# Moving three pieces of a VectorE step in front of the sum of g

## The chip, the cores and the metric

The kernel runs on one core of a Trainium2 chip. Its time is device microseconds of one launch. VectorE is called DVE here, ScalarE ACT, TensorE PE, GpSimd POOL and SyncE SP; each takes its instructions in the order in which they were written for it, and they wait for each other through counting semaphores.

## What is computed

Three stages follow each other: a linear attention with a decaying state, a dense layer pair with a clamped square between, and a layer of 8 experts of which each token takes one.

```python
for t in range(S):                          # S = 768; B, H, D = 4, 8, 48
    cur = einsum('bhd,bhe->bhde', u * k[t], v[t])
    y[t] = einsum('bhd,bhde->bhe', r[t], state + cur)
    state = w * state + einsum('bhd,bhe->bhde', k[t], v[t])
h = x @ w_in                                # x = y as (3072, 384); w_in 384 x 2048
g = where(h >= 1, h, where(h <= -1, 0, (h + 1) ** 2 / 4))
x = g @ w_out                               # 2048 x 384
...                                         # expert of each token, h = relu(x @ w1[e]), out = gate * (h @ w2[e])
```

## The kernel before

**Chunks and slots.** The 3072 tokens of the dense pair are six chunks of 512 (`c`), and in each chunk the 2048 hidden columns are 16 slots of 128 (`f`, the loops at lines 624, 880 and 1180). For a slot, PE makes h in nine matmuls (L1192, three row blocks by three products of rounded halves), and two slots later multiplies g down in nine more (L1174). In between, DVE and ACT make g out of h:

- DVE clamps h into `mid` (L890), ACT makes `above`, the part of h over 1 (L633), and squares `mid` (L634);
- DVE adds the two: this is **the sum of g** (L902, semaphore `g_sum`);
- ACT rounds g (L640, `g_hi`), and DVE subtracts what was rounded off (L877, `g_low`), one slot later, right behind the clamp of the next slot.

**Attention steps.** The attention of the next chunk is made between these slots, in 20 steps `it` = 4 to 23 of 128 positions of one batch, one for every four slots of chunks 0 to 4. What a step does in its four slots:

- Second slot (`f % 4 == 1`), PE: `half_updates` (L1010, products of k and v by halves of 64 positions) and `half_score` (L1024), behind h of that slot.
- Second slot, DVE: `causal` (L757), two predicated copies that put the scores under the mask into `sc_half`; `add_update(it, 0)` (L780), which makes `half_state`, the state after half the step; `scale_k(it + 1)` (L721), the next step's k times a table of powers into `ks`; `add_update(it, 1)` (L780), which makes `sum_t`, the state after the step; and `scale_r(it + 1)` (L714).
- Third slot (`f % 4 == 2`), PE, behind h of that slot: `turn_k(it + 1)` (L947, four transposes of `ks`, waits for L721), then `half_ys(it)` (L1050 to L1068, waits for the masked copies, `half_state` and `sum_t`), then `turn_r(it + 1)` (L947 on `rs`, waits in line 972 for ACT's copy of the turned k), then the down product of two slots before.
- Third slot, ACT: `turned_k(it + 1)` (L544), the copy of the turned k out of PSUM, is the first thing of the slot, ahead of that slot's L633, L634 and L640; `turned_r` (L539) comes behind them.

So PE's order in a third slot is h, turn k, y, turn r, down. ACT's order from a second slot into a third one is L633, L634, L640 (it waits for the sum of g), then whatever hangs on that slot, then L544.

**What hangs on a slot.** In chunk 0 the weights are still being split into rounded halves: ACT rounds a piece of `w_out` and one of `w_in` (L534, L530) behind L640 in slots 1, 3, 5, 7, 9 and 11, in slot 13 a piece of `w_out` alone, and DVE subtracts the halves (L814, L819) in even slots. In slot 1 of chunks 1 to 5, ACT copies the chunk before out of PSUM (`x_rows`, L620, three copies) and issues its store (L622) behind L640. In slot 12 of chunk 2, DVE also finds the expert of the first chunk (`lead_first`, L333 to L340).

**What sets the order.** Nothing is scheduled by a tool: each engine's order is the order of the calls in its function, `vector` (line 664), `scalar` (527) and `tensor` (943). The waits sit in front of the instruction that needs them; a waiting instruction holds up all that is behind it on its engine.

Of the kernel before, what the change touches and what calls it, by code (L numbers as in the profile page):

```python
# [7 lines left out]
ALU = mybir.AluOpType  # L8
# [118 lines left out]
def stage_ab(nc, stack, consts, r, k, v, w, u, w_in, w_out, emb, tau, xT_dram):  # L127
# [11 lines left out]
    NM, NG = 3, 3  # L139
# [19 lines left out]
    def here(name, shape, dt=FP32):  # L159
        n = 4  # L160
        for s in shape[1:]:
            n *= s
        t = nc.alloc_sbuf_tensor_at(name, shape, dt, offset=base + used[0])
        used[0] += (n + 31) // 32 * 32
        assert used[0] <= room
        return t
# [19 lines left out]
    mid = here("mid", [P, NM, CT])  # L186
    above = here("above", [P, 2, CT])
# [45 lines left out]
    def set_at(name, at, banks):  # L233
# [37 lines left out]
               g_sum=NF1, g_hi=NF1, g_lo=NF1, g_used=NF1, x_ready=KD - 1, x_out=KD, x_sq=KD, sq_sum=KD - 1)  # L271
# [4 lines left out]
    def wait(eng, name, step, n=None):  # L276

        per = PER.get(name, 1)
        value = step * per + (per if n is None else n)
        if value > 0:  # L280
            eng.wait_ge(S[name], value)

    def raises(ins, name):
        ins.then_inc(S[name], 1)

    def tile_set(it):
        return first[it] if it < B else set_a
# [67 lines left out]
    def rk_here(eng, it):  # L355
        if it < B:
            eng.wait_ge(first_loaded[it], 32)
        else:
            eng.wait_ge(rk_loaded[it % B], it // B * 32)
# [304 lines left out]
    def vector(dve, x):  # L664
# [23 lines left out]
        def emb_squares():  # L688
            dve.wait_ge(emb_loaded, 48)
            e_link(dve.tensor_tensor(e_sq, e_sb, e_sb, ALU.mult))  # L690
            e_link(dve.tensor_reduce(e_ss[:, :], e_sq, AX.X, ALU.add))
# [18 lines left out]
        def scale_r(it):  # L710
            a = tile_set(it)
            rk_here(dve, it)
            wait(dve, "rt_done", 1 if it == B else it - 1)
            raises(dve.tensor_tensor(a.rs[:, :, 0:D], rkv[:, it % B, 0], tab_r[:, :, :], ALU.mult), "r_scaled")  # L714

        def scale_k(it):
            a = tile_set(it)
            rk_here(dve, it)
            wait(dve, "u_done", 1 if it == B else it - 1)
            wait(dve, "kt_done", 1 if it == B else it - 1)  # L720
            raises(dve.tensor_tensor(a.ks[:, :, 0:D], rkv[:, it % B, 1], tab_k[:, :, :], ALU.mult), "scaled")  # L721
# [17 lines left out]
        def own_weight(it):  # L739
            wait(dve, "q_ready", it - 1)  # L740
            own_products(dve, it, ruk)

        def own_sum(it):
            wait(dve, "ruk_done", it)
            diagonal_here(dve, it - B)
            src = first_ruk[it] if it < B else ruk
            raises(dve.tensor_reduce(q[:, it % B], src[:, :, :], AX.X, ALU.add), "q_ready")  # L747

        def causal(it):

            a = tile_set(it)
            diagonal_here(dve, it)
            for odd in range(2):
                wait(dve, "sc_done", it, odd + 1 if it < B else 2)
                given = mask if it < B else half_mask
                src = a.banks[odd][:, :].rearrange("p (h t) -> p h t", h=NPAIR) if it < B else half_scores(odd)
                raises(dve.copy_predicated(sc_tile(it)[:, odd::2, :], given[:, :, :].bitcast(INT32), src), "masked")  # L757

        def next_state(it):

            n, b, a = it // B, it % B, tile_set(it)
            step = w_step[:, :, :].rearrange("p q e -> p (q e)")
            if n == 0:
                dve.wait_ge(stepped, 1)
                wait(dve, "u_done", it)
                raises(dve.tensor_tensor(state[:, b], state_bank(it)[:, 0:HD], step, ALU.mult), "stated")
                return
            wait(dve, "summed", it - B)
            wait(dve, "y_done", it)
            raises(dve.tensor_tensor(state[:, b], sum_t[:, :], step, ALU.mult), "stated")  # L770

        def add_update(it, half):

            dst, src = (half_state, state[:, it % B]) if half == 0 else (sum_t, half_state)
            wait(dve, "u_done", it)
            wait(dve, "sc_done", it)
            if half:
                wait(dve, "halved", it - B)
            for odd in range(2):
                last = dve.tensor_tensor(own_block(dst[:, :], odd), half_update(half, odd), own_block(src[:, :], odd), ALU.add)  # L780
            raises(last, ("halved", "summed")[half])

        def rows_low(it):
            c, b, a = it // B, it % B, tile_set(it)
            cols = slice(b * P, (b + 1) * P)
            wait(dve, "x_hi", it)
            if it < B:
                last = dve.tensor_tensor(x0T[:, c % 2, 1, :, cols], a.banks[1][:, 0:HD].rearrange("p (k t) -> p k t", k=KD),  # L788
                                         x0T[:, c % 2, 0, :, cols].bitcast(FP32), ALU.subtract)
            else:  # L790
                for half in range(2):
                    at = b * P + half * HT
                    last = dve.tensor_tensor(x0T[:, c % 2, 1, :, at:at + HT], half_y(half),
                                             x0T[:, c % 2, 0, :, at:at + HT].bitcast(FP32), ALU.subtract)
            raises(last, "x_lo")
# [78 lines left out]
        def g_low(c, f):  # L874
            wait(dve, "g_hi", c, f + 1)
            at = c * NF1 + f
            raises(dve.tensor_tensor(g_p[:, at % NG, 1], mid[:, at % NM], g_p[:, at % NG, 0].bitcast(FP32),  # L877
                                     ALU.subtract), "g_lo")

        for c in range(NC):  # L880
            attn = c < NC - 1
            for f in range(NF1):
                it = (c + 1) * B + f // 4
                at = c * NF1 + f
                if attn and f % 4 == 3:
                    rows_low(it)
                    if it < LAST:
                        next_state(it)
                wait(dve, "h_done", c, f + 1)
                raises(dve.tensor_scalar(mid[:, at % NM], h_ps[f % 2][:, :], -1.0, 1.0, ALU.max, ALU.min), "clamped")  # L890
                if f:
                    g_low(c, f - 1)
                elif c:
                    g_low(c - 1, NF1 - 1)
                if c == 0 and f == 0:
                    own_sum(B)
                    scale_k(B)
                    next_state(1)
                    next_state(2)
                    next_state(3)  # L900
                wait(dve, "squared", c, f + 1)
                raises(dve.tensor_tensor(mid[:, at % NM], mid[:, at % NM], above[:, f % 2], ALU.add), "g_sum")  # L902
                if attn and f % 4 == 1:
                    if it == B:
                        dve.wait_ge(halves_filled, 5)
                    causal(it)
                    add_update(it, 0)
                    if it + 1 < NTILE:
                        scale_k(it + 1)
                    if it < LAST:  # L910
                        add_update(it, 1)
                    if it + 1 < NTILE:
                        scale_r(it + 1)
                if attn and f % 4 == 3 and it + 1 < NTILE:
                    if it + 1 in OWN_DVE:
                        own_weight(it + 1)
                    own_sum(it + 1)
                if c == 0 and f % 2 == 0:
                    if f < NF1 - 2:
                        win_low(f // 2 + 1)  # L920
                    wout_low(f // 2)
                if c == 0 and f == 5:
                    emb_squares()
                if c == 0 and f == 9:
                    emb_norms()
                if c == 0 and f == 13:
                    emb_rows()
                if c == 1 and f == 0:
                    emb_turned()
                if c and f in (4, 6):  # L930
                    sum_squares(c - 1, f // 2 - 1)
                if c and f == L_SLOT:
                    logits_t(c - 1)
                if c and f == L_SLOT + 1:
                    logits_out(c - 1)
                if c == 2 and f == LEAD_AT:
                    lead_first()
                if c == NC - 1:
                    x.vector_ahead(dve, f)
# [1162 lines left out]
```

## Time and profile before

| | us |
|---|---|
| median of 3 runs | 731.38 (730.85 to 731.61) |
| the profiled execution, its own time | 728.37 |
| its span, first to last instruction | 726.6 |
| PE busy in it | 705.8 (97%) |
| DVE busy | 416.6 (57%) |
| ACT busy | 311.9 (43%) |
| POOL busy | 104.3 (14%) |

The span is the stretch that the trace covers; the 1.8 us between it and the execution's own time lie around it. The profiled execution is 3.0 us under the median of the runs without a profile. Busy time is summed over an engine's instructions. The granted clock of PE is full in every slice of the span. Chunk 0 is about 26 to 112 us, chunks 1 to 4 end near 440 us, and the experts begin after 510 us.

### The profile page before, as it was taken

The numbers are of one execution on the slowest core, as the hardware profiler recorded it, in microseconds if no ns is written. First come the engines' busy times: TensorE is split into PE (matmuls) and PEld (weight loads), VectorE is DVE, ScalarE is ACT, GpSimd is POOL, SyncE is SP. The second block draws the span as 40 slices with busy tenths as digits, with TensorE's granted clock in tenths as the row PEclk, the third lists the DMA queues.
The fourth block names the chain that finished last, engine by engine and source line by source line (L and its number), as shares of the span: only waits on it lengthen the run. The fifth ranks groups of instructions, "written<-read, shape, count | busy, mean of one in ns | idle before, by whom it ended". The sixth has DMA issues, their size and how long they took to land.

```text
span 726.6 us, 16588 instructions
## 1 busy us (share of the span) xinstructions
PE 705.8 (97%) x6835; PEld 592.7 (82%) x6836; DVE 416.6 (57%) x776; ACT 311.9 (43%) x560; POOL 104.3 (14%) x153
## 2 busy tenths in 40 slices
PE   6999999999999999999999999999999999999997
PEld 5777778888888878888888788888789989998986
DVE  6988877666667676666667544566373232323222
ACT  4566665544454445544455344655522112112120
POOL 7400022222112222220122200000230000000000
PEclk9999999999999999999999999999999999999999
DMA  9895111211121011211010000321302020202111
GB/s 159 206 213 112 35 33 45 57 34 35 34 78 34 9 27 34 78 35 33 13 46 2 2 2 1 131 87 44 135 1 87 1 87 1 87 0 87 36 51 47
DMA packets 88338, 40.67 MB, mean 56 GB/s; under 512 B 77112, under 2 KB 84928, under 8 KB 88256
## 3 DMA queue, kind: packets, MB, share of 16 engines
q1 hardware_dynamic: 86400, 34.61, 19.6%
q10 hardware_dynamic: 1856, 4.93, 1.9%
q8 instruction: 56, 0.92, 0.5%
q14 instruction: 26, 0.21, 0.1%
HBM read 30.10 MB, written 9.44 MB: 54 GB/s over the span
## 4 chain that ended last, share of the span: by engine, by line
PE 85%; DVE 6%; issue 3%; ACT 3%; SPq 3%; DMA 0%; DVEq 0%
PE x_ps L1174 24%; PE h_ps L1192 23%; PE a_ps L1870 14%; PE h_ps L1884 7%; PE x_ps L1884 7%; PE l_ps L947 2%; PE a_ps L1050 1%; ACT mid L634 1%; PE a_ps L1010 1%; PE a_ps L1024 1%; DVE mid L890 1%; PE a_ps L1068 1%; PE a_ps L1061 1%; DVE mid L902 1%; SPq L399 1%
## 5 line engine op out<-in xcount | busy, mean ns | idle before, releaser
L1174 PE MATMUL x_ps<-g_p,wout_hi 128*128 128x512 f32 x576 | 182.8, 398 | 0.8 <-issue 0.7
L1192 PE MATMUL h_ps<-x0T,win_hi 128*128 128x512 f32 x576 | 178.3, 391 | 0.8 <-DVE x0T L788 0.8
L1192 PEld LDWEIGHTS h_ps<-x0T,win_hi 128*128 128x128 f32 x576 | 107.5, 188 | 23.5 <-DVE x0T L788 0.9
L1174 PEld LDWEIGHTS x_ps<-g_p,wout_hi 128*128 128x128 f32 x576 | 104.6, 188 | 22.5 <-issue 1.4
L633 ACT ACTIVATE above<-h_ps,minus_one 128x512 f32<-128x512 f32 x96 | 66.1, 688 | 119.0 <-DVE mid L890 118.5
L1174 PE MATMUL x_ps<-g_p,wout_lo 128*128 128x512 f32 x288 | 112.6, 391 | 0.0
L1192 PE MATMUL h_ps<-x0T,win_lo 128*128 128x512 f32 x288 | 112.2, 390 | 0.0
L902 DVE TENSOR_TENSOR mid<-mid,above 128x512 f32<-128x512 f32 x96 | 71.9, 749 | 69.1 <-ACT mid L634 69.1
L1870 PE MATMUL a_ps<-x0T,w_p 128*128 128x512 f32 x432 | 107.6, 395 | 0.6 <-issue 0.6
L2013 DVE SCALAR_TENSOR_TENSOR g_p<-a_ps,g_p 128x512 fp32r<-128x512 f32 x48 | 33.2, 692 | 129.8 <-ACT g_p L1797 126.8
L890 DVE TENSOR_SCALAR mid<-h_ps 128x512 f32<-128x512 f32 x96 | 66.3, 691 | 70.9 <-PE h_ps L1192 70.2
L1797 ACT ACTIVATE g_p<-a_ps 128x512 fp32r<-128x512 f32 x48 | 28.8, 600 | 158.5 <-PE a_ps L1870 153.3
L1870 PEld LDWEIGHTS a_ps<-x0T,w_p 128*128 128x128 f32 x432 | 80.4, 188 | 16.9 <-issue 1.0
L640 ACT ACTIVATE g_p<-mid 128x512 fp32r<-128x512 f32 x96 | 60.9, 634 | 77.4 <-DVE mid L902 77.4
L877 DVE TENSOR_TENSOR g_p<-mid,g_p 128x512 fp32r<-128x512 f32 x96 | 72.8, 758 | 0.0
L634 ACT ACTIVATE mid<-mid,half_col 128x512 f32<-128x512 f32 x96 | 68.4, 713 | 0.0
L1174 PEld LDWEIGHTS x_ps<-g_p,wout_lo 128*128 128x128 f32 x288 | 54.1, 188 | 12.7 <-issue 1.0
L1192 PEld LDWEIGHTS h_ps<-x0T,win_lo 128*128 128x128 f32 x288 | 54.0, 188 | 11.4
L1884 PE MATMUL h_ps<-w_p,g_p 128*128 128x384 f32 x288 | 58.5, 338 | 0.0
L1884 PE MATMUL x_ps<-w_p,g_p 128*128 128x384 f32 x288 | 58.3, 338 | 0.0
L484 POOL TENSOR_TENSOR sc_half<-half_ident,q 128x512 f32<-128x512 f32 x17 | 17.8, 1046 | 262.1 <-DVE q L747 262.1
L1884 PEld LDWEIGHTS h_ps<-w_p,g_p 128*128 128x128 f32 x288 | 51.6, 188 | 3.9 <-issue 0.2
(254 smaller groups left out, 688.5 us busy)
## 6 DMA issues: line engine op xcount, KB each, us to landing
xr<-xT_scratch SPq DMA_DIRECT2D x8, 768.0 KB, 4.8
rkv<-in_v SPq DMA_DIRECT2D x24, 192.0 KB, 3.3
xT_scratch<-xbuf ACTq DMA_DIRECT2D x6, 768.0 KB, 3.8
out<-acc SPq DMA_DIRECT2D x12, 384.0 KB, 2.8
rkv<-in_r SPq DMA_DIRECT2D x20, 192.0 KB, 3.9
rkv<-in_k SPq DMA_DIRECT2D x20, 192.0 KB, 3.6
win_raw<-in_moe_w_in SPq DMA_DIRECT2D x48, 64.0 KB, 3.2
wout_raw<-in_moe_w_out SPq DMA_DIRECT2D x4, 768.0 KB, 6.3
```

What stands on the lines that cost most here:

```text
L633: raises(act.activation(above[:, f % 2], h_ps[f % 2][:, :], ACT.Relu, bias=minus_one[:, :]), "over")
L634: raises(act.activation(mid[:, at % NM], mid[:, at % NM], ACT.Square, bias=half_col[:, :], scale=0.5), "squared")
L640: raises(act.activation(g_p[:, at % NG, 0], mid[:, at % NM], ACT.Copy), "g_hi")
L877: raises(dve.tensor_tensor(g_p[:, at % NG, 1], mid[:, at % NM], g_p[:, at % NG, 0].bitcast(FP32), ALU.subtract), "g_lo")
L890: raises(dve.tensor_scalar(mid[:, at % NM], h_ps[f % 2][:, :], -1.0, 1.0, ALU.max, ALU.min), "clamped")
L902: raises(dve.tensor_tensor(mid[:, at % NM], mid[:, at % NM], above[:, f % 2], ALU.add), "g_sum")
L1174: last = pe.matmul(x_ps[kk][:, :], (wout_hi, wout_lo)[a][:, f, cols], g_p[:, at % NG, b], start=(f == 0 and n == 0), stop=(f == NF1 - 1 an ...
L1192: last = pe.matmul(h_ps[f % 2][:, :], (win_hi, win_lo)[a][:, f // QF, kk, cols], x0T[:, c % 2, b, kk], start=(kk == 0 and n == 0), stop=(k ...
L1797: raises(act.activation(h_p[:, f % NH, 0], h_ps[f % 2][:, :], ACT.Relu), "h_hi")
L1870: last = pe.matmul(h_ps[f % 2][:, :], w1_p[:, p, kk, f * P:(f + 1) * P], x_p[:, par, q, kk], start=(kk == 0 and n == 0), stop=(kk == KD - ...
L1884: last = pe.matmul(y_ps[t][:, 0:HD], h_p[:, f % NH, p, t * P:(t + 1) * P], w2_p[:, q, f], start=(f == 0 and n == 0), stop=(f == NF2 - 1 an ...
L2013: raises(dve.scalar_tensor_tensor(h_p[:, f % NH, 1], h_ps[f % 2][:, :], 0.0, h_p[:, f % NH, 0].bitcast(FP32), ALU.max, ALU.subtract), "h_lo")
```

## The change

The sum of g of a second slot, wait and all, moves down past three calls: DVE now makes the masked copies, `half_state` and the next `ks` first, then the sum of g, then `sum_t` and `rs`.

```diff
-                wait(dve, "squared", c, f + 1)
-                raises(dve.tensor_tensor(mid[:, at % NM], mid[:, at % NM], above[:, f % 2], ALU.add), "g_sum")
                 if attn and f % 4 == 1:
                     if it == B:
                         dve.wait_ge(halves_filled, 5)
                     causal(it)
                     add_update(it, 0)
                     if it + 1 < NTILE:
                         scale_k(it + 1)
+                wait(dve, "squared", c, f + 1)
+                raises(dve.tensor_tensor(mid[:, at % NM], mid[:, at % NM], above[:, f % 2], ALU.add), "g_sum")
+                if attn and f % 4 == 1:
                     if it < LAST:
                         add_update(it, 1)
                     if it + 1 < NTILE:
                         scale_r(it + 1)
```

No instruction is added or left out, and the order of PE, ACT, POOL and SP stays as it was. Line 902 is line 909 in the changed kernel.

DVE in slot 5 of chunk 0 (step 5), from the subtraction of slot 4 to the scaling of r, before:

```order
L877 TENSOR_TENSOR g_p<-mid,g_p 128x512
L902 TENSOR_TENSOR mid<-mid,above 128x512
L757 COPY_PREDICATED sc_half<-mask,a_ps 128x4x64 x2
L780 TENSOR_TENSOR half_state<-a_ps,state 64x4x48 x2
L721 TENSOR_TENSOR ks<-rkv,tab_k 128x8x48
L780 TENSOR_TENSOR sum_t<-a_ps,half_state 64x4x48 x2
L714 TENSOR_TENSOR rs<-rkv,tab_r 128x8x48
```

And the same place in the changed kernel:

```order
L877 TENSOR_TENSOR g_p<-mid,g_p 128x512
L757 COPY_PREDICATED sc_half<-mask,a_ps 128x4x64 x2
L780 TENSOR_TENSOR half_state<-a_ps,state 64x4x48 x2
L721 TENSOR_TENSOR ks<-rkv,tab_k 128x8x48
L909 TENSOR_TENSOR mid<-mid,above 128x512
L780 TENSOR_TENSOR sum_t<-a_ps,half_state 64x4x48 x2
L714 TENSOR_TENSOR rs<-rkv,tab_r 128x8x48
```

The sum of g stood in front of the five instructions of the three calls and now stands behind them; `sum_t` and `rs` keep their place at the end. The other 19 steps change in the same way.

DVE in slot 13 of chunk 2 (step 15), where the last instruction of the search for the first expert comes just ahead, before:

```order
L340 TENSOR_SCALAR lead_69<-lead_69 1x8
L890 TENSOR_SCALAR mid<-h_ps 128x512
L877 TENSOR_TENSOR g_p<-mid,g_p 128x512
L902 TENSOR_TENSOR mid<-mid,above 128x512
L757 COPY_PREDICATED sc_half<-mask,a_ps 128x4x64 x2
```

And in the changed kernel:

```order
L340 TENSOR_SCALAR lead_69<-lead_69 1x8
L890 TENSOR_SCALAR mid<-h_ps 128x512
L877 TENSOR_TENSOR g_p<-mid,g_p 128x512
L757 COPY_PREDICATED sc_half<-mask,a_ps 128x4x64 x2
L780 TENSOR_TENSOR half_state<-a_ps,state 64x4x48 x2
```

The masked copies follow the subtraction directly, with the sum of g further down.

## Rows read from the trace of the kernel before

**Rows 1.** Busy time by stretch: us, then PE, PEld, DVE, ACT, POOL, PEclk, DMA share, GB/s

```profile
26.00:108.00 82.00, 76.61 (x1014) 62.31 (x1015) 68.60 (x129) 51.23 (x99) 10.67 (x17) 1.00 0.51 114
108.00:440.00 332.00, 331.73 (x4169) 270.37 (x4168) 217.42 (x402) 160.82 (x283) 65.04 (x80) 1.00 0.15 33
```

**Rows 2.** Waits of PE: us in total, times, longest us

```profile
PE l_ps L947 <- DVE ks L721: 4.5, 4, 1.4
PE a_ps L1050 <- DVE sum_t L780: 0.9, 5, 0.2
```

**Rows 3.** Timeline, third slot of chunk 1's last step: start us, us, engine, line, operation

```profile
187.76 0.39 PE L1192 MATMUL h_ps<-x0T,win_lo 128*128 128x512 f32 x1
...
190.12 0.66 PE L947 MATMUL l_ps<-ident,rs 128*128 128x128 f32 x4
```

**Rows 4.** Timeline, chunk 0, second and third slot of step 5

```profile
56.30 0.68 DVE L877 TENSOR_TENSOR g_p<-mid,g_p 128x512 fp32r<-128x512 f32 x1
...
57.75 0.69 DVE L902 TENSOR_TENSOR mid<-mid,above 128x512 f32<-128x512 f32 x1 [0.77 <-ACT mid L634]
...
58.36 0.77 DVE L757 COPY_PREDICATED sc_half<-mask,a_ps 128x256 f32<-128x256 int32 x2
...
59.02 0.83 ACT L534 ACTIVATE wout_hi<-wout_raw 128x768 fp32r<-128x768 f32 x1
...
59.41 0.39 PE L1192 MATMUL h_ps<-x0T,win_lo 128*128 128x512 f32 x1
...
59.75 0.83 ACT L530 ACTIVATE win_hi<-win_raw 128x768 fp32r<-128x768 f32 x1
...
60.36 0.72 DVE L780 TENSOR_TENSOR sum_t<-a_ps,half_state 64x192 f32<-64x192 f32 x2
60.39 0.65 PE L947 MATMUL l_ps<-ident,ks 128*128 128x128 f32 x4 [0.59 <-DVE ks L721]
...
61.14 0.60 ACT L544 ACTIVATE kT<-l_ps 128x512 f32<-128x512 f32 x1 [0.56 <-PE l_ps L947]
61.23 0.43 PE L1050 MATMUL a_ps<-rT,state 128*32 128x64 f32 x16 [0.19 <-DVE sum_t L780]
...
62.83 0.66 PE L947 MATMUL l_ps<-ident,rs 128*128 128x128 f32 x4
```

**Rows 5.** Timeline, chunk 2, third slot of step 15

```profile
270.38 0.39 PE L1192 MATMUL h_ps<-x0T,win_lo 128*128 128x512 f32 x1
...
273.29 0.66 PE L947 MATMUL l_ps<-ident,rs 128*128 128x128 f32 x4
```

**Rows 6.** Waits, 26 to 110 us, DVE for h

```profile
DVE mid L890 <- PE h_ps L1192: 0.5, 2, 0.3
```

**Rows 7.** Timeline, chunk 0, step 4, to the clamp of slot 3

```profile
34.94 1.04 DVE L877 TENSOR_TENSOR g_p<-mid,g_p 128x512 fp32r<-128x512 f32 x1
...
36.39 0.69 DVE L902 TENSOR_TENSOR mid<-mid,above 128x512 f32<-128x512 f32 x1 [0.41 <-ACT mid L634]
...
41.47 0.66 PE L947 MATMUL l_ps<-ident,rs 128*128 128x128 f32 x4
...
46.28 0.69 DVE L890 TENSOR_SCALAR mid<-h_ps 128x512 f32<-128x512 f32 x1 [0.33 <-PE h_ps L1192]
```

**Rows 8.** Timeline, chunk 0, step 7: where r is turned

```profile
106.89 0.66 PE L947 MATMUL l_ps<-ident,rs 128*128 128x128 f32 x4
```

**Rows 9.** Timeline, chunk 1, step 8: the sum of g and ACT behind it

```profile
122.61 0.69 DVE L902 TENSOR_TENSOR mid<-mid,above 128x512 f32<-128x512 f32 x1 [0.77 <-ACT mid L634]
...
123.88 1.56 ACT L620 ACTIVATE xbuf<-x_ps 128x512 f32<-128x512 f32 x3
...
125.46 0.39 ACTq L622 DMA_DIRECT2D xT_scratch<-xbuf  x1
...
127.81 0.66 PE L947 MATMUL l_ps<-ident,rs 128*128 128x128 f32 x4
```

**Rows 10.** Timeline, one of SP's issues of a load in chunk 0

```profile
54.58 2.33 SPq L386 DMA_DIRECT2D rkv<-in_k  x1
```

## The prediction, before the result was known

> **What bounds the kernel now.** I read the busy time by stretch first. In chunks 1 to 4 PE is busy 331.73 of 332.00 us [rows 1]: nothing that DVE does there can shorten them, it can only lengthen them. In chunk 0 PE is busy 76.61 of 82.00 us, and DVE 68.60 [rows 1]. So the only room is what PE waits for, and the waits of PE name it: 4.5 us in four waits for DVE's `ks` (L721) and 0.9 us in five for `sum_t` (L780) [rows 2]. Four of each are the steps 4 to 7 of chunk 0; the fifth is step 15, where DVE comes late from the search for the first expert. The last view is the timeline of those places, beside a step that waits for nothing.
>
> What a late step costs is read as one distance on PE: from the start of the last h matmul of the third slot to the turn of r. Where nothing is late it is 190.12 - 187.76 = 2.36 us [rows 3]. In step 5 it is 62.83 - 59.41 = 3.42 us [rows 4], 1.06 lost; in step 15 it is 273.29 - 270.38 = 2.91 us [rows 5], 0.55 lost. Of the 1.06 the two waits name 0.59 + 0.19 [rows 4]; the other 0.28 is the overlap with the last h matmul that a turn on time has. Five steps with that addition make 4.5 + 0.9 + 5 x 0.28 = 6.8 us: the most that the change can bring.
>
> **What moves, and by how much.** No instruction comes or goes; only DVE's order changes. In step 5 DVE starts g_low at 56.30, then sits idle 0.77 us for ACT's square, starts the sum of g at 57.75, the masked copies at 58.36 and `sum_t` at 60.36 [rows 4]. So an operation of 512 columns takes 0.61 us from start to start (58.36 - 57.75), and the block of copies, half state and `ks` takes 2.00 us (60.36 - 58.36). These take the place of the idle time: g_low, 0.61, block, 2.00, sum of g, 0.61, `sum_t`. That is 3.22 us from g_low to `sum_t` in place of 4.06.
>
> - `sum_t` and all that follows it on DVE: 0.84 us earlier.
> - `ks`: a further 0.61 us earlier, since the sum of g is now behind it: 1.45 us. The wait of 0.59 for it in step 5 is gone, and those of the other steps, up to 1.4 us [rows 2], all but gone.
> - The sum of g: 2.61 us after g_low in place of 1.45, so 1.16 us later.
>
> A rule of the Trainium skill speaks for a little less. Here the copies start at 58.36, 0.08 us before the sum of g in front of them has ended at 58.44 [rows 4]. VectorE: DVE Perf Modes, section The DRAIN you can't avoid, says that after an operation the next one does not start until the pipe is empty, with an exception for operations that are not held. By that rule a step would win only its plain idle time of 0.77 us, and the sum below would be 3.0 us in place of 3.2. I go by the row.
>
> **What is late next.** Who waits for the later sum of g? First L640 on ACT, and all that stands behind it there: in step 5 the two splits and the copy of the turned k (L544). The first split starts 1.27 us behind the sum (59.02 - 57.75), the second 0.73 us later (59.75); L544 could come another 0.73 us later and takes 0.60 [rows 4]. So ACT has the turned k out 3.33 us behind the sum of g. PE needs it for the turn of r. Two paths to that turn in step 5:
>
> - through `sum_t`: PE's y starts 0.87 us behind the start of `sum_t` (61.23 - 60.36) and takes 1.60 (62.83 - 61.23): 60.36 - 0.84 + 2.47 = 61.99;
> - through ACT: 57.75 + 1.16 + 3.33 = 62.24, and about 0.06 for the semaphore: 62.30.
>
> ACT's path decides: PE wins 62.83 - 62.30 = 0.53 us there, while DVE itself is 0.84 ahead and keeps that as long as it need not wait for PE. In chunk 0 it waits for h only twice, 0.5 us in all [rows 6], so mostly it keeps it. The down product needs g_low of its slot only two slots later, which 1.16 us do not endanger.
>
> **Step by step.**
> - Step 4: g_low takes 1.04 us there and the idle time is only 0.41 [rows 7]. Copies at about 35.90, sum of g at 37.90, ACT's copy done 3.33 later at 41.23, turn of r at 41.30 against 41.47: 0.16 us. The clamp of slot 3 waits for h, 0.33 us [rows 7], so DVE falls back to PE: 0.16 is carried on.
> - Step 5: DVE 0.16 + 0.84 = 1.00 ahead, PE 0.16 + 0.53 = 0.69.
> - Step 6, the same pattern: DVE 1.84, PE 1.00 + 0.53 = 1.53.
> - Step 7: only one split hangs on slot 13, so ACT's path is 0.73 shorter, and `sum_t` decides again: DVE and PE 1.84 + 0.84 = 2.68. The turn of r moves from 106.89 [rows 8] to about 104.2.
> - Step 15: `ks` and `sum_t` come early enough for PE: the whole 0.55.
> - The other 15 steps: PE waits for neither piece, so nothing is won. In most, nothing hangs between L640 and L544. In slot 1 of chunks 1 to 4 the three copies of `x_rows` and the issue of the store do: they end at 125.85, so L544 could end at 126.45 if it waited for nobody [rows 9]. With 1.16 us more that is 127.61, and PE turns r at 127.81: 0.2 us in hand, so no loss, but this is the thinnest place.
>
> Sum: 2.68 + 0.55 = 3.2 us. Against the profiled execution, 728.37 becomes 725.1; that execution is 3.0 us under the median of the runs, so on the median of 731.38 I take off the same 3.2: **728.2 us**. If ACT's path decided in all four steps of chunk 0 and DVE carried nothing over, it would be 0.16 + 3 x 0.53 + 0.55 = 2.3 us; if it decided nowhere, 4 x 0.84 + 0.55 = 3.9 at the most. Own range 727.5 to 729.1.
>
> **Rivals.**
> - *Partial.* ACT's chain behind the sum of g takes the gain back in steps 4 to 6, and DVE falls back at the clamps as it does in step 4 [rows 7]. Step 7 (0.84) and step 15 (0.55) remain: 1.4 us, 730.0. For it: three of four steps have two splits of 0.83 us in that chain [rows 4]. Against it: only two waits for h in all of chunk 0 [rows 6]. Chance 0.11.
> - *More.* Once `ks` is early, PE reaches y early and `sum_t` turns out not to hold it: 6.8 us, 724.6. Against it: `sum_t` moves by 0.84 us only, and PE already waits 0.19 for it in step 5 [rows 4]. Chance 0.05.
> - *Nothing.* The change does not do what it says: the copies, which now come first, wait themselves (for the scores or the diagonal), and DVE's idle time stands in front of them in place of the sum of g. Then PE gets `ks` no earlier than needed: 0 to 0.5 us, 731.2. Chance 0.05.
> - *Slower.* In slot 1 of chunks 1 to 4 the issue of the store now falls 1.16 us later, nearer to the loads that SP issues once y is done. An issue takes 0.39 us there [rows 9]; the longest of SP's took 2.33 [rows 10]. If it took that, L544 would be 1.94 - 0.2 = 1.74 us late for the turn of r, four times: 7.0 us less the 3.2, 735.2. It decides from an issue of 0.39 + 0.2 + 3.2 / 4 = 1.4 us on. Against it: the issue would end at 127.0, before the turn of r at 127.8 [rows 9], and SP's loads wait for the y just ahead of that. Chance 0.04. Perfetto Trace Analysis of the Trainium skill (section Per-instruction lifecycle, its part DMA Instruction — HWDGE) speaks for this rival: two sequencers share one descriptor generator, an issue locks it for itself, and the profile counts the wait for that lock as part of the issue. No row here shows such a wait on ACT.
>
> **How the numbers follow.** The forecast has 0.75. The range goes from 727.0, below the forecast's own end by half the 0.76 us that the three runs differ, to 730.2, which takes in *partial*; out of it are *more*, *nothing* and *slower*, 0.14, and some of the forecast's own tails. A measurement of this kernel can tell about 0.2%, 1.46 us, from no change. Faster by more: the forecast, *more*, and a quarter of *partial*, whose 1.4 us lies at that edge: 0.75 + 0.05 + 0.03 = 0.83. Within: the rest of *partial* and *nothing*, 0.13. Slower: 0.04.
>
> **What would show it.** In the profile of the changed kernel DVE's idle time in front of the sum of g in second slots is gone; the wait of PE for `ks` falls from 4.5 us to under 0.5; in steps 4 to 6 PE waits for ACT's L544 ahead of the turn of r, by 0.3 us or so; PE's distance to the turn of r in step 15 is 2.4. L640 of second slots starts 1.2 us later behind its square. Wrong would be: waits of DVE at L757, a wait of PE ahead of the turn of r in slot 2 of chunks 1 to 4, or a turn of r in step 7 that is not 2 us or more earlier.

## The result, and the profile after

| us | before | changed |
|---|---|---|
| median of the runs made together | 731.12 (729.06 to 731.61, 4 runs) | 725.58 (725.35 to 725.87, 4 runs) |
| the profiled execution, its own time | 728.37 | 725.35 |
| its span | 726.6 | 723.6 |

The ratio is 0.9936 (95% interval 0.9916 to 0.9956): the changed kernel is faster. From profiled execution to profiled execution the time falls by 3.02 us and the span by 3.0; the forecast sum was 3.2. The forecast time, 728.2, and its range from 727.0 miss all the same.

The waits of PE from 26 to 440 us, in us in total, times and longest, answer to [rows 2]:

```profile
PE a_ps L1051 <- DVE sum_t L780: 2.1, 4, 0.8
PE h_ps L1193 <- DVE x0T L788: 0.7, 1, 0.7
PE l_ps L948 <- ACT kT L544: 0.6, 3, 0.2
PE l_ps L948 <- DVE ks L721: 0.5, 1, 0.5
```

The wait for `ks` has fallen from 4.5 us to 0.5. In its place PE waits for `sum_t`, 2.1 in place of 0.9, and three times for ACT's copy of the turned k, which it never did before. All are in chunk 0 (the one for `x0T` stands ahead of its first h); from 108 to 440 us this view has no row left. The busy time by stretch, with the columns of [rows 1]:

```profile
26.00:108.00 82.00, 78.69 (x1026) 64.59 (x1027) 70.11 (x132) 52.44 (x104) 10.76 (x17) 1.00 0.53 121
108.00:440.00 332.00, 332.00 (x4171) 270.93 (x4170) 216.09 (x403) 157.96 (x280) 65.05 (x80) 1.00 0.14 32
```

PE fills 2.08 us more of the stretch of chunk 0 than in [rows 1]. The timeline of step 5, beside [rows 4]:

```profile
56.22 0.68 DVE L877 TENSOR_TENSOR g_p<-mid,g_p 128x512 fp32r<-128x512 f32 x1
...
56.82 0.77 DVE L757 COPY_PREDICATED sc_half<-mask,a_ps 128x256 f32<-128x256 int32 x2
...
58.23 0.56 DVE L721 TENSOR_TENSOR ks<-rkv,tab_k 128x384 f32<-128x384 f32 x1
...
58.70 0.68 DVE L909 TENSOR_TENSOR mid<-mid,above 128x512 f32<-128x512 f32 x1
...
59.29 0.39 PE L1193 MATMUL h_ps<-x0T,win_lo 128*128 128x512 f32 x1
59.42 0.72 DVE L780 TENSOR_TENSOR sum_t<-a_ps,half_state 64x192 f32<-64x192 f32 x2
59.42 0.63 ACT L640 ACTIVATE g_p<-mid 128x512 fp32r<-128x512 f32 x1 [1.79 <-DVE mid L909]
59.53 0.60 PE L948 MATMUL l_ps<-ident,ks 128*128 128x128 f32 x4
59.96 0.83 ACT L534 ACTIVATE wout_hi<-wout_raw 128x768 fp32r<-128x768 f32 x1
...
60.29 0.43 PE L1051 MATMUL a_ps<-rT,state 128*32 128x64 f32 x16 [0.17 <-DVE sum_t L780]
...
60.70 0.83 ACT L530 ACTIVATE win_hi<-win_raw 128x768 fp32r<-128x768 f32 x1
...
61.43 0.57 ACT L544 ACTIVATE kT<-l_ps 128x512 f32<-128x512 f32 x1
...
62.15 0.63 PE L948 MATMUL l_ps<-ident,rs 128*128 128x128 f32 x4 [0.19 <-ACT kT L544]
```

DVE no longer idles in front of the sum of g; the idle time has moved to ACT, 1.79 us in front of L640. Behind L640 stand the two splits, and behind them L544 now ends too late for the turn of r, which waits 0.19 us for it. The last h of the third slot and the turn of r in steps 4, 6 and 7 of chunk 0 and in step 15, beside [rows 7, 8, 5]:

```profile
37.19 0.39 PE L1193 MATMUL h_ps<-x0T,win_lo 128*128 128x512 f32 x1
...
41.38 0.63 PE L948 MATMUL l_ps<-ident,rs 128*128 128x128 f32 x4 [0.19 <-ACT kT L544]
...
80.07 0.39 PE L1193 MATMUL h_ps<-x0T,win_lo 128*128 128x512 f32 x1
...
83.14 0.63 PE L948 MATMUL l_ps<-ident,rs 128*128 128x128 f32 x4 [0.19 <-ACT kT L544]
...
101.06 0.39 PE L1193 MATMUL h_ps<-x0T,win_lo 128*128 128x512 f32 x1
...
104.24 0.66 PE L948 MATMUL l_ps<-ident,rs 128*128 128x128 f32 x4
...
267.73 0.39 PE L1193 MATMUL h_ps<-x0T,win_lo 128*128 128x512 f32 x1
...
270.09 0.66 PE L948 MATMUL l_ps<-ident,rs 128*128 128x128 f32 x4
```

The same in the kernel before, in steps 4, 6 and 7, as far as [rows 7, 8] do not have it:

```profile
37.26 0.39 PE L1192 MATMUL h_ps<-x0T,win_lo 128*128 128x512 f32 x1
...
80.77 0.39 PE L1192 MATMUL h_ps<-x0T,win_lo 128*128 128x512 f32 x1
...
84.69 0.66 PE L947 MATMUL l_ps<-ident,rs 128*128 128x128 f32 x4
...
102.63 0.39 PE L1192 MATMUL h_ps<-x0T,win_lo 128*128 128x512 f32 x1
```

### The profile page after: what moved, and what is told of

The parts are those of the page before. It is cut to its first block, busy times and chain, and to the rows that moved or that the text cites. A ratio compares the mean times of both kernels' runs of the same rounds, so it can differ in the third digit from the quotient of the medians.

```text
span 723.6 us, 16588 instructions
## 1 busy us (share of the span) xinstructions
PE 704.8 (97%) x6835; PEld 592.8 (82%) x6836; DVE 415.4 (57%) x776; ACT 309.8 (43%) x560; POOL 104.5 (14%) x153
## 3 DMA queue, kind: packets, MB, share of 16 engines
HBM read 30.10 MB, written 9.44 MB: 55 GB/s over the span
## 4 chain that ended last, share of the span: by engine, by line
PE 85%; DVE 5%; SPq 3%; ACT 2%; issue 2%; DMA 1%; ACTq 0%; DVEq 0%
PE x_ps L1175 25%; PE h_ps L1193 23%; PE a_ps L1871 14%; PE h_ps L1885 7%; PE x_ps L1885 7%; PE l_ps L948 2%; PE a_ps L1051 1%; PE a_ps L1011 1%; DVE mid L909 1%; PE a_ps L1025 1%; PE a_ps L1069 1%; DMA wout_raw<-in_moe_w_out 1%; PE a_ps L1062 1%; SPq L399 1%; ACT mid L634 1%
## 5 line engine op out<-in xcount | busy, mean ns | idle before, releaser
L640 ACT ACTIVATE g_p<-mid 128x512 fp32r<-128x512 f32 x96 | 60.7, 633 | 98.5 <-DVE mid L909 98.5
```

What stands on the lines that cost most here:

```text
L640: raises(act.activation(g_p[:, at % NG, 0], mid[:, at % NM], ACT.Copy), "g_hi")
```

## The experiments

They ran on three chips. "Above" and "under" are differences of medians to a kernel on the same chip. The mean granted clock is that of one execution over its span; 1.000 is full clock. "The distance" of a step is the one of the prediction: on PE, from the start of the last h of the third slot to the turn of r.

**1 and 2. Both kernels again, unchanged.** 

> The kernel before, unchanged. The runs moved by 5.5 us (731.1 to 725.6), the two profiled executions only by 3.0 (728.4 to 725.4). Theory A: the step itself is worth 3.0 us, as the profiles have it, and the rest is scatter of the kernel before: its executions lie anywhere between 728 and 732, with the extra time in places that have nothing to do with the change; then the executions on this chip spread over 2 us or more, and a slow one has its PE waits for ks and sum_t as before (4.5 and 0.9 us in the profile). Rival B: the kernel before usually runs at 731, the profiled 728.4 was a lucky one, and the change takes away 5.5 us in a usual run; then a usual execution shows PE waits for ks and sum_t that add up to 7 us or more, or a granted clock that falls behind such a wait.

> The changed kernel, unchanged. Theory A: median 725.4 to 725.9 as before, ratio to the kernel before on the same chip between 0.9935 and 0.9965 according to how that one scatters; the spread of its own runs stays under 1 us. Rival B: the ratio stays at 0.9925 with an interval that leaves out 0.9959 (3.0 us).

The kernel before has 729.58 (728.81 to 731.59, 12 runs) in the one row and 729.11 (728.36 to 731.58, 23 runs) in the other; the changed kernel 725.87 (725.07 to 727.53, 6 runs), a ratio of 0.995 (0.9936 to 0.9963). So the gain on one chip is 3.2 us, and the kernel before is a kernel of 729 us, not of 731.4: theory A holds for its usual execution (the interval takes in 0.9959), and the granted clock of rival B tells some of its executions apart. They are sorted here by their granted clock: 26 of the 35 have a mean of 0.998 or more and a median of 729.04 us; nine have 0.997 or less and a median of 730.87. The spread of the changed kernel's own runs, forecast as under 1 us, was 2.5: its profiled execution, 727.53, is one with such a fall. The windows with the columns of [rows 1], and the first h of chunk 0:

```profile
26.00:28.00 2.00, 1.06 (x3) 0.88 (x4) 2.00 (x5) 1.06 (x4) 1.82 (x2) 0.76 0.98 337
28.00:30.00 2.00, 2.00 (x6) 1.55 (x5) 1.74 (x3) 0.00 (x0) 1.10 (x3) 0.50 0.91 218
30.00:32.00 2.00, 2.00 (x16) 1.85 (x14) 1.11 (x3) 0.84 (x1) 0.00 (x0) 0.89 0.63 179
```

```profile
26.94 1.15 PE L1193 MATMUL h_ps<-x0T,win_hi 128*128 128x512 f32 x2 [1.57 <-DVE x0T L788]
```

PE waited 1.57 us for the last rows of x (0.70 in the other execution of the changed kernel), and behind that the granted clock goes to 0.50, the 1.2 GHz level; it is on its way back in the window from 30 to 32 us. Its first h starts 1.0 us later than in the other execution (26.94 against 25.94), the turn of r in step 7 1.8 us later (106.08 against 104.24), and the span is 2.2 us longer (725.8 against 723.6): what is lost at the start of chunk 0 is not won back.

**3. `ks` back behind the sum of g.** In the changed order only `scale_k(it + 1)` goes back:

```diff
                     add_update(it, 0)
-                    if it + 1 < NTILE:
-                        scale_k(it + 1)
                 wait(dve, "squared", c, f + 1)
                 raises(dve.tensor_tensor(mid[:, at % NM], mid[:, at % NM], above[:, f % 2], ALU.add), "g_sum")
                 if attn and f % 4 == 1:
+                    if it + 1 < NTILE:
+                        scale_k(it + 1)
```

> The changed kernel, but the scaling of the next k goes back behind the sum of g (masked copies and half state stay in front). Theory (sum_t and ACT's chain behind the sum of g decide, ks does not): sum_t comes as early as in the changed kernel, the sum of g is 0.57 us later than before in place of 1.16, so ACT's copy of the turned k is no longer late and step 4 to 6 turn r by the path through sum_t: 0.3 us faster than the changed kernel, about 725.2 where that has 725.5; PE's waits ahead of the turn of r (0.6 us in three) are gone. Rival (ks is what PE needs, as the wait of 4.5 us says): the wait of PE for ks comes back by 0.6 us in each of steps 4 to 7, and the kernel is 1 to 2.4 us slower than the changed one.

Measured: 725.71 (724.87 to 727.52, 6 runs), where the changed kernel has 725.87; ratio to before 0.9952 (0.9936 to 0.9969). PE waits for `ks` again:

```profile
PE l_ps L948 <- DVE ks L721: 2.0, 3, 1.2
```

The time does not rise all the same, so the rival falls: the view of waits counts a wait that something else would have replaced. The waits for L544 are gone, as the theory had it, but the 0.3 us that it gave for them do not show: the medians differ by 0.16, which is too little to tell, and the distances of steps 5 to 7 sum to 8.99 us against 9.11 in the changed kernel. What carries the gain is that DVE fills its idle time, not which of its pieces goes first.

**4. `sum_t` too in front of the sum of g, in all steps.**

```diff
                     add_update(it, 0)
+                    if it < LAST:
+                        add_update(it, 1)
...
-                    if it < LAST:
-                        add_update(it, 1)
```

> The changed kernel with sum_t in front of the sum of g too, in all 20 steps. sum_t is 0.6 us earlier than in the changed kernel, the sum of g 0.76 us later. Theory (ACT's chain behind the sum of g is the next bound): the turn of r waits for ACT 0.6 us longer or more in each of steps 4 to 6, and in slot 2 of chunks 1 to 4, where 0.2 us were in hand, PE now waits 0.4 to 0.6 us for L544, four times: slower than the changed kernel by 2 to 4 us, 727.5 to 729.5. Rival (sum_t is the bound): faster than the changed kernel by 4 x 0.6 = 2.4 us, about 723.

Measured: 730.34 (729.41 to 733.61, 12 runs), 4.5 us above the changed kernel, more than the 2 to 4 of the theory, and 1.2 above the kernel before (ratio 1.0011, 0.9998 to 1.0025). The waits of PE:

```profile
PE l_ps L948 <- ACT kT L544: 5.5, 6, 1.3
PE a_ps L1069 <- issue: 1.9, 1, 1.9
PE h_ps L1193 <- DVE x0T L788: 1.4, 1, 1.4
PE l_ps L948 <- DVE ks L721: 0.4, 1, 0.4
PE a_ps L1051 <- DVE sum_t L780: 0.2, 1, 0.2
```

The wait for `sum_t` is all but gone, and that for L544 is 5.5 us, 2.9 of them in four places after 108 us, where the kernel had no wait. The wait of 1.9 us in front of L1069, in step 4, ends by nothing that the profile shows. The sum of g can be moved back as far as ACT's chain behind it allows, and the change already uses that up.

**5. The splits taken out of ACT's chain.** In chunk 0 the splits of second slots go into ACT's new idle time:

```diff
                 raises(act.activation(mid[:, at % NM], mid[:, at % NM], ACT.Square, bias=half_col[:, :], scale=0.5), "squared")
...
+                if c == 0 and f % 4 == 1:
+                    split_wout(f // 2 + 1)
+                    if f < NF1 - 3:
+                        split_win(f // 2 + 2)
                 wait(act, "g_sum", c, f + 1)
...
-                if c == 0 and f % 2 == 1 and f < NF1 - 1:
+                if c == 0 and f % 4 == 3 and f < NF1 - 1:
```

> Changed kernel; in chunk 0 the splits that hang on second slots (L534, L530) are moved on ACT from behind L640 to in front of its wait for the sum of g, into the idle time of 1.8 to 2.4 us that the change opened there. Theory (ACT's chain behind the later sum of g decides the turn of r in steps 4 to 6 of chunk 0): PE's three waits of 0.19 us for L544 are gone, sum_t decides in all four steps, 0.3 to 0.6 us under the changed kernel, about 725.4 where it has 725.8. Rival 1 (sum_t is as late as ACT anyway): waits for sum_t take the place of those for L544, the time stays. Rival 2 (the splits, of which the first waits for a load, hold up L640 and with it g): slower than the changed kernel by 0.5 us or more, with DVE waiting for L640 at L877.

Measured: 725.58 (724.97 to 726.28, 6 runs), 3.8 us under the kernel before on that chip (729.41, 27 runs; ratio 0.9939, 0.9919 to 0.9959). The waits of PE:

```profile
PE a_ps L1055 <- DVE sum_t L784: 2.4, 4, 0.8
PE h_ps L1197 <- DVE x0T L792: 0.6, 1, 0.6
PE l_ps L952 <- DVE ks L725: 0.3, 1, 0.3
PE a_ps L952 <- DVE state L770: 0.3, 1, 0.3
```

No wait for L544 is left, so it was the chain that the prediction named that held up the turn of r; and `sum_t` takes over close behind it. From the first h of chunk 0 to the turn of r in step 7 it is 104.18 - 26.24 = 77.94 us, against 104.24 - 25.94 = 78.30 in the changed kernel. These 0.36 us are no proof of a gain: step 4 alone has distances from 3.87 to 4.73 us in the three profiles of the changed kernel (the result, run 2 and the one made for run 6). Steps 5 to 7, whose distances sum to 9.05 to 9.11 us in these three, have 9.00 here: step 5 wins 0.28 us (2.86 to 2.58) and step 7 loses 0.21 (3.18 to 3.39). So rival 1 is right, and rival 2 did not come.

**6. Splits ahead and `sum_t` ahead, in chunk 0 only**, run twice, the second time beside the changed kernel:

```diff
                     if it + 1 < NTILE:
                         scale_k(it + 1)
+                    if c == 0:
+                        add_update(it, 1)
                 wait(dve, "squared", c, f + 1)
...
-                    if it < LAST:
+                    if c and it < LAST:
                         add_update(it, 1)
```

> As the run with the splits ahead, and in chunk 0 sum_t also stands in front of the sum of g (chunks 1 to 4 as in the changed kernel). Theory (with the splits out of ACT's chain that chain is 1.6 us shorter, so the sum of g can be another 0.72 us later): sum_t 0.61 us earlier in four steps, distances from the last h matmul to the turn of r in steps 5 to 7 near 2.4 us, 1.0 to 1.6 us under the changed kernel, about 724.5. Rival (ACT's chain takes it back, as it did where sum_t went in front in all steps): PE waits for L544 in chunk 0 again, the time stays at that of the changed kernel or is above it.

> The changed kernel once more, beside the next run on one chip. Theory: 3.3 to 3.6 us under the kernel before as on the other chip, a mean granted clock of 0.997 or less in fewer than one of six executions, since the wait for ks of step 4 is nearly gone. Rival (the falls have nothing to do with that wait): one of four, as with the kernel before.

> The kernel with the splits ahead and with sum_t in front of the sum of g in chunk 0 once more, beside the changed kernel on one chip. Theory (ACT's chain and sum_t decided between them in the changed kernel, and here both are shorter): 0.5 to 0.8 us under the changed kernel. Rival (what it gains at sum_t it loses at L544): within 0.2 us of the changed kernel.

Measured: first 725.19 (724.47 to 729.82, 10 runs; ratio to before 0.9937, 0.9918 to 0.9956), then 724.54 (724.23 to 726.18, 5 runs; 0.9935, 0.9917 to 0.9953) beside the changed kernel's 725.82 (725.1 to 727.76, 7 runs; 0.9952, 0.9935 to 0.9968) and the kernel before's 728.96 (15 runs). It is the lowest median of all, but 1.3 us lie under the 0.2% that a measurement can tell, and the executions overlap. In the two profiles made on one chip, the distances of steps 4 to 7 sum to 13.11 us against 13.80; more than half of that difference is step 4, which scatters. Steps 5 to 7 sum to 8.72 and 8.76 us in its two profiles, against 9.05 to 9.11 in the three of the changed kernel: some 0.3 us won, less than either theory had; step 5 is down to 2.36 us, and step 7 takes 0.28 more. The changed kernel lies 3.1 us under the kernel before here, a little less than the 3.3 to 3.6 forecast, and none of its seven executions has a mean clock of 0.997 or less. The waits of the second time:

```profile
PE l_ps L954 <- DVE ks L725: 1.6, 2, 1.2
PE h_ps L1199 <- DVE x0T L792: 1.6, 1, 1.6
PE l_ps L954 <- ACT kT L544: 0.6, 3, 0.2
PE a_ps L1057 <- DVE sum_t L784: 0.6, 3, 0.2
```

With the splits away, L544 and `sum_t` are late by the same 0.2 us in each of steps 4, 6 and 7: DVE's and ACT's chains are about even there, so another place for the sum of g would give to the one what it takes from the other. That is argued, not tried, and chunk 0 is not used up: its four distances are still 13.11 us, where four steps that wait for nothing take 4 x 2.36 = 9.44.

**7. The changed order only in chunks 1 to 4.**

```diff
+                if c == 0:
+                    wait(dve, "squared", c, f + 1)
+                    raises(dve.tensor_tensor(mid[:, at % NM], mid[:, at % NM], above[:, f % 2], ALU.add), "g_sum")
                 if attn and f % 4 == 1:
...
-                wait(dve, "squared", c, f + 1)
-                raises(dve.tensor_tensor(mid[:, at % NM], mid[:, at % NM], above[:, f % 2], ALU.add), "g_sum")
+                if c:
+                    wait(dve, "squared", c, f + 1)
+                    raises(dve.tensor_tensor(mid[:, at % NM], mid[:, at % NM], above[:, f % 2], ALU.add), "g_sum")
```

> The changed order only in chunks 1 to 4; chunk 0 as in the kernel before. Theory (of these 16 steps only step 15 had a late ks): 0.55 us under the kernel before, 728.5 where it has 729.1, a ratio of 0.999; PE's wait for ks stays at about 4 us in 3 or 4. Rival (the earlier ks also takes something off the other 15 steps): 1.5 us or more under the kernel before.

Measured: 729.22 (728.26 to 732.74, 12 runs), 0.2 us under the kernel before; ratio 0.9996 (0.9981 to 1.0011). The interval leaves out the rival's 1.5 us, so most of the gain is in chunk 0. In its profile step 15 has a distance of 2.36 us, so the 0.55 us of that step are won; in the time they are too little to tell. Its profile has a second place where the clock falls: the turn of k in step 4, and the windows from there.

```profile
39.90 0.78 PE L952 MATMUL l_ps<-ident,ks 128*128 128x128 f32 x4 [2.23 <-DVE ks L721]
```

```profile
40.00:42.00 2.00, 1.94 (x52) 1.60 (x52) 1.92 (x5) 0.74 (x3) 0.00 (x0) 0.57 0.74 161
42.00:44.00 2.00, 2.00 (x80) 1.66 (x73) 1.24 (x3) 1.25 (x2) 0.00 (x0) 0.57 0.58 120
44.00:46.00 2.00, 2.00 (x11) 1.67 (x10) 2.00 (x4) 1.56 (x4) 1.32 (x2) 1.00 0.63 113
```

**8. The start 1 us later.** On the kernel before, two products of 128x384 on DVE ahead of the first L814:

```diff
+            if j == 0:
+                for pad in range(2):
+                    dve.tensor_tensor(mid[:, NM - 1 - pad, 0:HD], flat(tab_k[:, :, :]), flat(tab_k[:, :, :]), ALU.mult)
```

> The kernel before with two extra products of 128x384 on DVE in front of the first subtraction of w_in's halves (L814), so that the first h of chunk 0 starts about 1 us later; the order of the sum of g is that of the kernel before. Theory (a late start, here of 1 us, costs more than itself, since TensorE's granted clock falls after a wait of 1.6 us ahead of the first h): granted clock near 0.5 to 0.7 for some us behind the first h in the profile, and 2 us or more above the kernel before, 731.1 or more where it has 729.1, so the start's scatter explains the medians near 731.4. Rival (the clock dip of the other profile had another cause): full clock behind the first h, 1.0 us above the kernel before, 730.1.

Measured: 729.65 (729.12 to 732.11, 12 runs) beside 729.41; ratio 1.0001 (0.9987 to 1.0015). The theory falls as put: the profiled execution, 732.11, does show a clock of 0.50 behind a wait of 1.59 us ahead of the first h, but only three of twelve executions have a mean clock of 0.997 or less, about the share of the kernel before on that chip (7 of 27), and the other nine have a median of 729.63, 0.5 us above the 729.10 of the kernel before at 0.998 or more. So the additions do not make the kernel before one of 731 us. How late the start was is known for the profiled execution alone: 27.07 us, where the profiles without the additions have anything from 25.94 to 26.94.

**9. `ks` of step 4 later.** On the kernel before, four reductions on DVE ahead of the masked copies of step 4:

```diff
                     if it == B:
+                        for pad in range(4):
+                            dve.tensor_reduce(mid[:, 2, H * pad:H * pad + H], tab_k[:, :, :], AX.X, ALU.add)
                         dve.wait_ge(halves_filled, 5)
```

> The kernel before with four reductions of 128x384 to 128x8 on DVE (about 0.46 us each from start to start, 1.8 us) in front of the masked copies of step 4, and nothing else. So PE's wait for ks in step 4 grows from 1.4 to 2.2 us to 3.2 to 4.0. Theory (a wait of PE there is what lets the granted clock fall in some executions of the kernel before, and the longer the wait the more executions it takes): a mean granted clock of 0.997 or less in 6 or more of 12 executions, where the kernel before has it in one of four; about 730.9 in the others and 733 in these. Rival (the falls come from elsewhere): one of four as before, median about 730.9, 1.8 us above the kernel before.

Measured: 732.67 (731.27 to 733.94, 9 runs) beside 728.96; ratio 1.0041 (1.0026 to 1.0057), and all nine executions have a mean clock of 0.996 or less. The longest wait for `ks`, then the windows behind it:

```profile
PE l_ps L949 <- DVE ks L721: 7.0, 4, 3.9
```

```profile
40.00:42.00 2.00, 0.00 (x0) 0.00 (x0) 1.96 (x6) 0.73 (x1) 0.00 (x0) 1.00 0.66 139
42.00:44.00 2.00, 1.47 (x36) 1.22 (x40) 1.89 (x5) 0.60 (x1) 0.02 (x1) 0.72 0.61 124
44.00:46.00 2.00, 2.00 (x93) 1.66 (x86) 1.24 (x3) 1.30 (x2) 0.39 (x2) 0.50 0.92 201
46.00:48.00 2.00, 2.00 (x11) 1.73 (x11) 2.00 (x3) 1.52 (x4) 0.00 (x0) 0.93 1.04 349
```

So a long wait of PE at this place does bring the clock down, as the theory had it. Of the 3.7 us above the kernel before, 1.8 are the reductions; the 1.9 that are left fit the lower clock, whose shortfall from 1.00 adds up to 2 x (0.28 + 0.50 + 0.07) = 1.7 us in these windows. In the kernel before the same wait is 1.4 to 2.2 us long, and the clock falls after it in some executions (2.23 us in run 7) and not in others (2.06 us in the profiles of runs 1 and 8).

## Why the prediction was right in its sum and wrong in its number

Held:
- **What bounds.** Chunk 0 and step 15 alone had room. The order in chunks 1 to 4 alone gave 0.2 us (run 7); step 15 went to 270.09 - 267.73 = 2.36 us, as a step that waits for nothing [rows 3], the whole 0.55.
- **What is late next.** ACT's chain behind the later sum of g decides in steps 4 to 6, by a wait of 0.19 us each (run 5 shows it by taking the splits out of that chain), and `sum_t` decides in step 7. L544 ends 62.00 - 58.70 = 3.30 us behind the sum of g; 3.33 was forecast. Two smaller terms offset each other: the sum of g came 58.70 - 56.22 = 2.48 us behind g_low, where 2.61 was put, and the turn of r 0.15 behind the end of L544, where 0.06 was put.
- **Step by step.** The distance shrinks in steps 4 to 7 by 0.02 us (4.21 to 4.19), 0.56 (3.42 to 2.86), 0.85 (3.92 to 3.07) and 1.08 (4.26 to 3.18); forecast were 0.16, 0.53, 0.84 and 1.15. Together it is 15.81 - 13.30 = 2.51 us in place of 2.68, and with the 0.55 of step 15 it is 3.06, the 3.0 of the span. The term that missed is step 4, where next to nothing was won; as that step scatters by more than this from execution to execution (run 5), one pair of profiles cannot size it.
- **The Trainium skill's rule on the pipe between two VectorE operations** (VectorE: DVE Perf Modes, section The DRAIN you can't avoid) would have given 3.0 in place of 3.2, by the estimate of the prediction. In step 5 the trace sides with the row: from g_low to `sum_t` it is 59.42 - 56.22 = 3.20 us, 0.86 less than before, where the row gave 0.84 and the rule 0.77. Between g_low and the copies it is 0.60 us (56.82 - 56.22) where g_low takes 0.68, as the section's exception allows; between the sum of g and `sum_t` it is 0.72 where the sum takes 0.68, as the rule has it. So two of the three terms were off and made up for each other: the block took 1.88 us and the sum of g 0.72, where 2.00 and 0.61 were put.
- **The rivals.** *Partial* and *nothing* did not come, *more* neither: its 724.6 lies nearest to the measured time, but PE did wait for `sum_t`, for 2.1 us, which it ruled out. *Slower* did not: the store's issue stayed at 0.39 us at the most, and PE never waited in chunks 1 to 4.

The step that failed is one sentence: **"that execution is 3.0 us under the median of the runs, so on the median of 731.38 I take off the same 3.2"**. It carried a difference of 3 us, which nothing in the profile explained, over to the changed kernel as if it were a constant. It is none. The kernel before has medians of 729.11, 729.41 and 728.96 us on three chips; 3.2 off these gives 725.8 to 726.2, and the changed kernel has 725.58 to 725.87. From 728.37, the profiled execution, the sum gave 725.1, and its counterpart took 725.35. The three runs that were shown had 730.85 to 731.61. Of the 77 executions of the kernel before in these experiments, 15 have 730.85 us or more, and 13 of those a mean granted clock of 0.997 or less. So the three were probably executions with a fall of the clock, but their clock is not known; and if every execution had that share, three such among the five of the first series (with 728.37 and 729.06) would come about once in twenty. Why that series lay so high stays open. (The range has a slip too: half of 0.76 below 727.5 is 727.1, not 727.0. Neither would have taken in the result.)

And a term that was missing: a wait of PE can cost more than its length. Of 101 executions of kernels with the old order in chunk 0 (before, runs 7 and 8), 24 have a mean granted clock of 0.997 or less; of 56 with the sum of g moved back there (the changed kernel, runs 3 to 6), three. In the profiles of the former PE waits 1.4 to 2.2 us for `ks` in step 4, in those of the latter 0.2 to 1.2. On the chip of runs 1 to 4 the kernel before lost 730.87 - 729.04 = 1.8 us by it. So beside the 3.1 to 3.3 us between executions at full clock (729.04 to 725.73, 728.92 to 725.82), the change makes such falls rarer, worth some 0.2 x 1.8 = 0.4 us in the mean of many runs, an estimate. It was worth more against the three runs shown. Run 9 shows that a longer wait for `ks` makes the fall more frequent; that the shorter one is what made it rarer is argued from the counts. What decides between two executions with the same wait stays open.

## What to carry to other kernels

A sum of terms read from one profiled execution holds for that execution and others like it; if its time and the median of the unprofiled runs differ by as much as the change is worth, find out why before you take the one from the other, and let the range reach from both. An operation that waits for another engine can give its place to work that doesn't, until the chain behind it on the other engine is as late as what was won: look there for what hangs in that chain and could go into the idle time that opens. A place where TensorE waits for a microsecond or two is worth removing beyond its length, because the clock may fall after it.

## What the runs showed of the hardware

- After waits of PE of 1.57 us (run 2), 1.59 (run 8) and 2.23 (run 7) the granted clock fell; in the windows of run 2 it stands at 0.50, the 1.2 GHz level. After two waits of 2.06 us (runs 1 and 8), one of 1.58 (the second profile of run 6) and one of 1.65 (ahead of the first h in run 9) it stayed at 1.00. With the wait of 3.9 us (run 9) nine of nine executions show a fall in their mean clock.
- A fall cost about the same each time: the shortfall from 1.00 over the windows shown is 1.7 us in runs 2, 7 and 9 (in run 2 it is 2 x (0.24 + 0.50 + 0.11)).
- An operation of 512 columns on DVE is followed by the next one after 0.61 us in most places (42.45 and 43.06 in the changed kernel, the sum of g and a subtraction), but after 0.72 us where `sum_t` comes next (58.70 and 59.42): `sum_t` starts only once the operation in front has ended. So it does in the kernel before, where `ks` starts at 59.77, takes 0.56 and is followed by `sum_t` at 60.36. No run was made to tell why.
